# A mixer's first product as seven half-size products, and a reordered first head pair

### Which function is being tuned?

```python
# q, k, v: (2, 8, 768, 64); centroids: (8, 16, 64); everything float32
q_assign = argmax(q_n @ c_n.T); k_assign = argmax(k_n @ c_n.T)
mask = q_assign[..., :, None] == k_assign[..., None, :]
attn = softmax(where(mask, q @ k.T / 8, -1e9)) @ v
x = attn with heads merged                        # (2, 768, 512)
k = relu(xk @ w_k); x = sigmoid(xr @ w_r) * ((k * k) @ w_v)
u = x + (relu(x.T @ w_tok1) @ w_tok2).T           # token mixer
h2 = relu(u @ w_ch1) @ w_ch2                      # w_ch1: (512, 1536), w_ch2: (1536, 512)
out = u + h2
```

### What was edited?

First, the beginning of the first pair of heads is in another order. GpSimd writes the query masks of the first pair before the low key parts. The masks of the second pair are computed inside the first slot of the pipeline instead of ahead of it, the similarities of the third pair begin in slot 2 instead of slot 1, and a part of the second pair's similarities stands where seven of the dummy matmuls (`warm`) stood.

Second, `u @ w_ch1` is computed for a whole batch (768 tokens) as a 2 x 2 block product by seven products of half-size blocks: each has 6 output tiles x 2 contraction tiles x 3 passes. GpSimd makes four sums of weight quarters and the low parts of all seven weight operands, ScalarE the high parts; sums of token quarters (128 x 2 x 384) are made by VectorE for the first two and by GpSimd for the others. VectorE adds each product from PSUM to the quarters of `h2` in SBUF, and the ReLU is cut from there. The products of both batches stand ahead of all products by `w_ch2`, the last stage is unrolled where it was a loop, and the result is added in place and stored from `xt`. The high and low parts of `w_ch2` are made during the second batch's products. The allocations in SBUF and the semaphores that go with all this are left out here.

```diff
+HF2 = NF2 // 2
+PRODUCTS = 7
+MINUS, PLUS = ALU.subtract, ALU.add
...
+    def slots(first, last):
+
+        made, like = ExitStack(), ExitStack()
+        parts = [[sb(made, f"c1w{i}{n}", [P, 2, F2 // 2], F32R) for n in "hl"] for i in range(first, last)]
+        made.close()
+        whole = [[sb(like, f"c1s{i}{n}", [P, 2, F2 // 2]) for n in "hl"] for i in range(first, last)]
+        like.close()
+        return parts, whole
+
+    c1w, c1s = slots(0, 4)
+    c2w = [[sb(top, f"c2w{i}{n}", [P, NF2 // 4, DM], F32R) for n in "hl"] for i in range(4)]
...
+    second_h2 = sb(top, "second_h2", [P, NF2, S])
+    h2w = [[sb(top, f"h2w{i}{n}", [P, 4, HALF], F32R) for n in "hl"] for i in range(3)]
+    uh = sb(top, "uh", [P, 2, 2, HALF], F32R)
+    ul = sb(top, "ul", [P, 2, 2, HALF], F32R)
...
+
+    def quadrant(r, c):
+        return w_ch1[r * 2 * P:(r + 1) * 2 * P, c * F2 // 2:(c + 1) * F2 // 2].rearrange("(k p) f -> p k f", p=P)
...
+    def quarter(b, r, n):
+
+        return xt[:, b * PPB + 2 * r:b * PPB + 2 * r + 2, 1 + n * HALF:1 + (n + 1) * HALF]
+
+    def product_bank(f):
+
+        return (ps_s[:, f, 0:HALF] if f < 4 else ps_v[:, f - 4, 0:HALF])
+
+    def corner(b, r, n, f):
+
+        return h2[b][:, r * HF2 + f, n * HALF:(n + 1) * HALF]
+
+    WHOLE_OPERANDS = {0: (0, 0), 5: (1, 0), 6: (1, 1)}
+
+    def operand(b, i):
+
+        return quarter(b, *WHOLE_OPERANDS[i]) if i in WHOLE_OPERANDS else usum[:, :, :]
+
+    SUM_OF = {1: 0, 2: HF2, 3: 3 * HF2, 4: 4 * HF2, 5: 6 * HF2, 6: 7 * HF2}
+    SUMS = 8 * HF2
+
+    def operand_low(engine, g):
+        engine.wait_ge(uh_done, g + 1)
+        engine.tensor_tensor(ul[:, g % 2, :, :], operand(g // PRODUCTS, g % PRODUCTS), f32(uh[:, g % 2, :, :]),
+                             MINUS).then_inc(ul_done, 1)
+
+    def operand_sum(engine, g):
+
+        b, i = g // PRODUCTS, g % PRODUCTS
+        first, second, op = {1: (quarter(b, 1, 1), quarter(b, 0, 1), MINUS),
+                             2: (usum[:, :, :], quarter(b, 0, 0), PLUS),
+                             3: (usum[:, :, :], quarter(b, 1, 0), MINUS),
+                             4: (quarter(b, 0, 1), quarter(b, 0, 0), MINUS)}[i]
+        engine.wait_ge(ul_done, g)
+        engine.tensor_tensor(usum[:, :, :], first, second, op).then_inc(usum_done, 1)
...
     def sims_slot(p):
 
-        return 1 if isinstance(p, int) and p == 0 else 0
+        return 2 if isinstance(p, int) and p == 0 else 0
...
+            if n == N_TOK - 1:
+                sp.wait_ge(z_ready, NBLK * PPB)
+                for i, (to, r, c) in enumerate(((c1s[0][1], 0, 0), (c1s[2][0], 0, 1), (c1s[3][1], 1, 1))):
+                    sp.dma_start(to[:, :, :], quadrant(r, c)).then_inc(c1_in[i], 16)
+                sp.wait_ge(v_ready, NBLK * PPB)
+                sp.dma_start(c1s[5][1][:, :, :], quadrant(1, 0)).then_inc(c1_in[3], 16)
+
+        for j in range(NBLK):
             for t in range(PPB):
                 sp.wait_ge(result_done, GIVEN + j * PPB + t + 1)
-                sp.dma_start(out_t[j, t, :, :], result[:, t, :]).then_inc(out_done, 16)
-
-        with sp.Fori(0, NBLK) as j:
-            store(j)
+                sp.dma_start(out_t[j, t, :, :], tokens(j, t)).then_inc(out_done, 16)
...
             clear_row(0)
-            pool.wait_ge(onehot_step, 5)
+            query_masks(0, 0)
             first_key_low(0)
-            query_masks(0, 0)
             pool.wait_ge(q_zeroed, 2)
             first_query_low(0)
...
         first_parts()
+        pool.wait_ge(onehot_step, 10)
         value_parts(0, 0, 0)
...
             cut(n)
         pool.wait_ge(z_ready, NBLK * PPB)
         pool.wait_ge(mixl_done, NBLK * MIX)
-        for n in range(N_WV, N_C1):
+        for n in range(N_WV, N_TOK):
             cut(n)
+
+        def c1_sum(i, a, b, op):
+            pool.tensor_tensor(c1s[i][1][:, :, :], a[:, :, :], b[:, :, :], op).then_inc(c1_step, 1)
+
+        def c1_low(i, highs):
+            pool.wait_ge(c1_high, highs)
+            pool.tensor_tensor(c1w[i][1][:, :, :], c1s[i][1][:, :, :], f32(c1w[i][0][:, :, :]), MINUS).then_inc(c1_step, 1)
+
+        a11, a21, a22, a12 = c1s[0][1], c1s[2][0], c1s[3][1], c1s[5][1]
+        s3, s2, s1, s4 = c1s[1][1], c1s[2][1], c1s[4][1], c1s[6][1]
+        pool.wait_ge(c1_in[0], 16)
+        pool.wait_ge(c1_in[1], 16)
+        c1_sum(1, a11, a21, MINUS)
+        pool.wait_ge(c1_in[2], 16)
+        pool.wait_ge(c1_step, 1)
+        c1_sum(2, a22, s3, MINUS)
+        pool.wait_ge(c1_step, 2)
+        c1_low(1, 2)
+        c1_low(0, 2)
         pool.wait_ge(v_ready, NBLK * PPB)
-        pool.wait_ge(x2_done, GIVEN + NBLK * PPB)
-        for n in range(N_C1, N_C2):
-            cut(n)
+        c1_sum(4, a21, a22, PLUS)
+        pool.wait_ge(c1_step, 5)
+        c1_low(3, 3)
+        pool.wait_ge(c1_in[3], 16)
+        c1_sum(6, a12, s2, MINUS)
+        pool.wait_ge(c1_step, 7)
+        c1_low(2, 4)
+        c1_low(4, 5)
+        c1_low(5, 6)
+        c1_low(6, 7)
+
+        def c2_low(n):
+
+            _, hi, lo = pieces[n]
+            pool.wait_ge(w_hi, n + 1 - (N_WV - N_W1))
+            pool.tensor_tensor(lo, staged(n, lo), f32(hi), MINUS).then_inc(w_lo_pool, 1)
+
+        for g in range(2, PRODUCTS * B):
+            operand_low(pool, g)
+            if 1 <= (g + 1) % PRODUCTS <= 4:
+                operand_sum(pool, g + 1)
+            if 0 <= g - PRODUCTS - 2 < 4:
+                c2_low(N_C1 + g - PRODUCTS - 2)
...
+        def operand_high(g):
+            b, i = g // PRODUCTS, g % PRODUCTS
+            if g >= 2:
+                act.wait_ge(c_ready, HF2 * (g - 1))
+            if i in WHOLE_OPERANDS:
+                act.wait_ge(u_done, 2 * PPB * (b + 1))
+            else:
+                act.wait_ge(usum_done, 4 * b + i)
+            act.activation(uh[:, g % 2, :, :], operand(b, i), ACT.Copy).then_inc(uh_done, 1)
+
+        def keep_product(b):
+            for f in range(HF2):
+                act.wait_ge(c_ready, HF2 * PRODUCTS * b + f + 1)
+                act.activation(corner(b, 0, 0, f), product_bank(f), ACT.Copy).then_inc(kept_done, 1)
+
+        def c1_high_part(i):
+            act.activation(c1w[i][0][:, :, :], c1s[i][1][:, :, :], ACT.Copy).then_inc(c1_high, 1)
+
+        def c2_high_part(n):
+            act.wait_ge(c_ready, (PRODUCTS + n - N_C1 + 1) * HF2)
+            act.wait_ge(stage_in[n % 2], landed(n))
+            act.activation(pieces[n][1], staged(n, pieces[n][1]), ACT.Copy).then_inc(w_hi, 1)
+
+        def relu_high(j, f):
+            if j > 0:
+                act.wait_ge(h2_used, (NF2 - 1) * (j - 1) + f + 1) if f < NF2 - 1 else act.wait_ge(y_ready, PPB * j)
+            act.activation(h2w[f // 4][0][:, f % 4, :], h2[j // 2][:, f, j % 2 * HALF:(j % 2 + 1) * HALF],
+                           ACT.Relu).then_inc(h2h_done, 1)
 
         keep_turned(0)
+        act.wait_ge(z_ready, NBLK * PPB)
+        act.wait_ge(c1_in[0], 16)
+        c1_high_part(0)
+        act.wait_ge(c1_step, 1)
+        c1_high_part(1)
+        act.wait_ge(c1_in[2], 16)
+        c1_high_part(3)
         keep_h1(0)
         keep_turned(1)
-        act.wait_ge(u_done, 2 * PPB)
-        u_high(0)
+        act.wait_ge(c1_step, 5)
+        c1_high_part(2)
+        c1_high_part(4)
+        act.wait_ge(c1_in[3], 16)
+        c1_high_part(5)
+        act.wait_ge(c1_step, 7)
+        c1_high_part(6)
+        operand_high(0)
+        operand_high(1)
         keep_h1(1)
-        with act.Fori(0, NBLK - 1) as j:
-            channels(j, True)
-        channels(NBLK - 1, False)
+        for b in range(B):
+            keep_product(b)
+            for i in range(2, PRODUCTS + 2 if b < B - 1 else PRODUCTS):
+                operand_high(PRODUCTS * b + i)
+                if b > 0 and i < 6:
+                    c2_high_part(N_C1 + i - 2)
+        act.wait_ge(sum_done, SUMS)
+        for f in range(NF2):
+            if f % 4 == 0:
+                act.wait_ge(c_ready, HF2 * (PRODUCTS + 4 + f // 4 + 1))
+            relu_high(0, f)
...
                         scores(q, 1 - i, 0, half)
+                    if isinstance(p, int) and p == 0 and n == 0 and half == 1:
+                        pe.wait_ge(q_zeroed, 2)
+                        masks(1)
                     between(1 + half)
...
                 if isinstance(p, int) and p == 0 and n == 0:
+                    between(3)
                     for half in range(2):
                         spread(1, half, ps_v[:, half, :])
...
-        warm(4)
+        warm(2)
         pe.wait_ge(cblk_ready, 2)
 
         for x in range(2):
             for t in range(KC):
                 sims(0, 0, 0, x, t)
-        for x in range(2):
-            for t in range(KC):
-                sims(1, 1, 0, x, t, ps_v[:, 0, :])
+        for t in range(KC):
+            sims(1, 1, 0, 0, t, ps_v[:, 0, :])
         masks(0)
-        warm(2)
+        for t in range(2):
+            sims(1, 1, 0, 1, t, ps_v[:, 0, :])
         spread(0, 0)
         spread(0, 1, ps_v[:, 1, :])
```

(213 more changed lines are left out.)

### Where does the old version spend its time?

How to read it: one execution, slowest core, us unless ns; L and a number is a source line. 1 busy time by engine, 2 the same in 40 slices (tenths; PEclk the granted TensorE clock), 3 DMA queues, 4 the chain that set the end, 5 groups by cost and what they waited for, 6 DMA issues and landing times.

```text
span 706.0 us, 10916 instructions
## 1 busy us (share of the span) xinstructions
PE 685.3 (97%) x3765; PEld 630.2 (89%) x3765; DVE 373.4 (53%) x661; ACT 302.4 (43%) x637; POOL 213.1 (30%) x177
## 2 busy tenths in 40 slices
PE   9789999999999999999999999999999999999998
PEld 6477888888888887789999999988999999999998
DVE  4746587778778877975762534457321230230210
ACT  2535777676777776873361524211120120120210
POOL 7654766656665749100000000249000000000000
PEclk7879999999999999999999999999999999999999
DMA  7250717162542603030000000252000000000000
GB/s 227 71 154 1 176 27 202 29 173 72 130 107 50 146 12 120 30 123 28 0 0 0 0 0 1 89 181 89 1 1 24 22 0 33 11 0 33 11 11 33
DMA packets 29953, 42.69 MB, mean 60 GB/s; under 512 B 15328, under 2 KB 18144, under 8 KB 29920
## 3 DMA queue, kind: packets, MB, share of 16 engines
q1 hardware_dynamic: 29920, 42.28, 21.1%
HBM read 22.61 MB, written 3.15 MB: 36 GB/s over the span
## 4 chain that ended last, share of the span: by engine, by line
PE 82%; DVE 7%; issue 4%; POOLq 2%; ACT 2%; DMA 2%; POOL 1%; DVEq 0%; SPq 0%; ACTq 0%
PE ps_s L1081 8%; PE ps_s L1082 8%; PE ps_s L1083 8%; PE ps_v L1082 8%; PE ps_v L1081 8%; PE ps_v L1083 8%; PE ps_v L975 8%; PE ps_s L951 4%; PE ps_x L927 4%; PE ps_s L952 4%; PE ps_s L883 2%; DVE halfmax L1294 2%; PE ps_v L968 2%; PE ps_x L1081 2%; PE ps_x L1083 2%
## 5 line engine op out<-in xcount | busy, mean ns | idle before, releaser
L1294 DVE TENSOR_REDUCE halfmax<-ps_x 128x1 f32<-128x384 f32 x186 | 101.4, 553 | 59.9 <-PE ps_x L927 58.3
L582 POOL TENSOR_TENSOR plo<-whole,phi 128x768 fp32r<-128x768 f32 x42 | 76.6, 1824 | 70.0 <-ACT phi L694 69.0
L927 PE MATMUL ps_x<-k,q 128*128 128x384 f32 (+1 forms) x186 | 91.2, 493 | 4.1 <-DVE halfmax L1294 3.1
L859 ACT ACTIVATE h2h<-ps_s 128x384 fp32r<-128x384 f32 x48 | 23.6, 492 | 155.4 <-PE ps_s L1083 155.4
L975 PE MATMUL ps_v<-probs,vones 128*128 128x384 f32 x200 | 82.8, 501 | 0.1
L951 PE MATMUL ps_s<-q,k 128*128 128x384 f32 x192 | 71.3, 372 | 0.0
L1490 DVE SCALAR_TENSOR_TENSOR h2l<-ps_s,h2h 128x384 fp32r<-128x384 f32 x48 | 26.8, 557 | 74.6 <-ACT h2h L859 74.6
L952 PE MATMUL ps_s<-q,k 97*128 97x384 f32 (+1 forms) x192 | 65.8, 343 | 0.0
L1083 PE MATMUL ps_v<-h2h,c2l 128*128 128x384 f32 x192 | 64.2, 334 | 0.0
L1082 PE MATMUL ps_s<-ul,c1h 128*128 128x384 f32 x192 | 64.2, 334 | 0.0
L1082 PE MATMUL ps_v<-h2l,c2h 128*128 128x384 f32 x192 | 64.2, 334 | 0.0
(11 more groups left out here) (185 smaller groups left out, 1711.3 us busy)
## 6 DMA issues: line engine op xcount, KB each, us to landing
stage<-in_w_ch SPq DMA_DIRECT2D x8, 768.0 KB, 4.5
k<-kh SPq DMA_DIRECT2D x28, 192.0 KB, 3.3
q<-qh SPq DMA_DIRECT2D x28, 192.0 KB, 3.5
qraw<-in_q_t SPq DMA_DIRECT2D x8, 384.0 KB, 4.5
kraw<-in_k_t SPq DMA_DIRECT2D x8, 384.0 KB, 5.1
vones<-in_v SPq DMA_DIRECT2D x16, 192.0 KB, 4.1
out_t<-result SPq DMA_DIRECT2D x16, 192.0 KB, 1.9
k<-kl SPq DMA_DIRECT2D x14, 192.0 KB, 3.9
```

What stands on the lines that cost most here:

```text
L582: pool.tensor_tensor(plo[k % 2][:, :], whole[k % 2][:, :], f32(phi[k % 2][:, :]), ALU.subtract).then_inc(plo_done, 1)
L927: pe.matmul(rough_bank(q, n), q1[i][h][r, t * P:(t + 1) * P], k1[i][h][r, half * HALF:(half + 1) * HALF], start=True, stop=True).then_inc( ...
L1294: dve.tensor_reduce(halfmax[:, n // 2, n % 2:n % 2 + 1], rough_bank(q, n), AX.X, ALU.max).then_inc(halfmax_ready, 1)
```

### How long did it take before?

| what | value |
|---|---|
| time, median of 3 runs (lowest, highest) | 702.11 us (701.67, 708.86) |
| the profiled execution's own time | 707.74 us |
| its span in the profile | 706.0 us |
| PE busy | 685.3 us, 97% of the span |
| DVE, ACT, POOL busy | 53%, 43%, 30% |
| PE's share of the chain that ended last | 82% |

### What did the forecast say?

The prediction took TensorE to bound the kernel where the second part acts, and summed 702.1 - 12.5 + 0.5 + 4 - 2.5 = 691.6 us, range 686.5 to 697.5 us.

### What happened to the run time?

The kernel now needs 1.5% less time.

| | kernel before | changed kernel |
|---|---|---|
| median of 4 (lowest, highest) | 702.16 us (701.67, 708.86) | 692.62 us (692.0, 693.88) |
| ratio, 95% interval | | 0.985 (0.9823 to 0.9876) |
| profiled execution, its span | 707.74 us, 706.0 us | 693.88 us, 692.1 us |

What follows compares the result with a forecast made beforehand.

Steps and rivals of the forecast that it cites:

- Seven products for eight: Channel mixer's first product: 504 matmuls for two batches instead of 576, the 72 saved worth 12.5 us.
- The operands keep up: Channel mixer's half-size products: the next operand takes about 5 us against TensorE's 6.25 us per product; 0.5 us allowed.
- The rival: Operands take 7 us instead of 5, fourteen products stretch 0.75 us each, token mixer stalls 7 us; 707 us.
- A wait in the token mixer: Before h1's low parts: four VectorE operations beside GpSimd's take about 11 us, so TensorE waits some 4 us.
- The new beginning: First head pair: TensorE's waits of 1.5 us (one-hots) and 2.1 us (keys) shrink, counted as 2.5 us gained.

### Why the prediction came out as it did

The forecast was 691.6 us, and 692.6 us was measured. The largest term held. The total is as close as 1 us partly by luck: a cost and a gain were both sized too small, and their errors offset each other.

- **Seven products for eight, -12.5 us: held.** The forecast took 72 matmuls away at 0.174 us. The last stage, from the first product by `w_ch1` to the end, went from 202.9 to 190.3 us, 12.6 us less; with the new beginning alone it stayed at 202.8 us. This is the main cause of the measured gain.
- **The operands keep up, 0.5 us allowed for stalls: nothing was needed.** TensorE issued the 504 matmuls of the seven products of both batches in 87.4 us without a wait. The rival, in which GpSimd and VectorE hold each other up until each product stretches, didn't come: VectorE's additions there take one operand from PSUM and measured 0.552 us each, no more than with GpSimd idle (0.555 us in the last stage of the kernel before).
- **A wait in the token mixer, +4 us: mechanism right, size short.** The forecast said that VectorE's two sums and two low parts would be held up by GpSimd's long two-input operations, take 11 us, and make TensorE wait 4 us. They took 9.8 us from start to end with a copy between them, and TensorE waited 3.9 us (0.8 us at that place before). But the step counted the wait alone: behind it the next 15 matmuls ran at the low clock, nearly all 0.32 us apart instead of 0.173, another 2.1 to 2.5 us. The stage that holds it, mixer and token mixer together, grew by 5.7 us. With GpSimd's last three weight operations postponed by a single wait, on the same chip, the wait and the low clock both vanished and the kernel was 6.1 us faster than the changed one (684.45 against 690.56 us). So the hold-up is shown as the cause, and its full price is 6.1 us. The Trainium skill, "SBUF — State Buffer", section "SBUF: two separate sides", describes such a pair as an exclusive lock on shared ports that lasts a whole instruction, for a VectorE operation with two SBUF inputs against a GpSimd operation that reads SBUF. The trace agrees: VectorE's operations of this shape took 2.75 and 4.14 us instead of 0.96, each ending 0.8 us behind the GpSimd operation.
- **The new beginning, -2.5 us: undersized.** Alone it gained 5.2 us (3.0 to 7.4) on one chip. What the change in the medians leaves beside the two later stages (12.6 us gained, 5.7 lost) is less: 2.6 us in the first measurement, 4.1 us on another chip. The forecast took its 2.5 us from two waits, 1.5 us for the second pair's one-hots and 2.1 us for the third pair's keys. It passed over a third wait in the trace of the kernel before, 2.6 us ahead of the first pair's maximum rows, behind which the clock was low again (0.60 from 54 to 57 us). With the third pair's similarities put back to their old slot and pace, and VectorE's cluster choice with them, that wait returned and the kernel lost 3.7 us (694.23 against 690.56 us). So most of the start's gain comes from the place and pace of these similarities. Some 1.5 us of that wait is a VectorE operation held up by GpSimd, 2.03 us instead of 0.55, the same mechanism as in the token mixer; its share of the cost wasn't measured by itself.
- **What is open.** The start's worth is known only as some 2.6 to 5.2 us, since the same start came out differently in two profiles: a granted clock of 0.84 and 0.72 (20 to 40 and 40 to 60 us) in one, of 1.00 and 0.91 in the other, with the mixer begun 6.9 us apart. The new start, too, reached the mixer anywhere from 283.0 to 286.6 us in five profiles. What sets that wasn't tested. The masks' and GpSimd's new order weren't run by themselves.

### What carries over to other kernels?

When a change gives VectorE operations with both inputs in SBUF, look at what GpSimd does in that stretch: price each such operation at the rest of GpSimd's current operation plus about its own time, and move GpSimd's work if it isn't needed yet. Here one wait put into GpSimd's program, for parts that TensorE first uses over 40 us after they were made, was worth 6.1 us, half of what the whole seven-product scheme saves. And price a wait of TensorE of some microseconds together with the matmuls behind it at the low clock.

### What the hardware did that was not expected

- A wait of 3.9 us cost 6.1 us. TensorE had been at the full clock; after the wait its matmuls started 0.32 us apart for about 5 us, at a granted clock of 0.50 (491 to 496 us), the lower of its two levels (1.2 of 2.4 GHz), then 0.173 us again.
- GpSimd is held up too, but little: its low part took 4.21 us instead of 3.5 us where it started beside a VectorE operation that ended 0.85 us later.
- Two executions of the same start, in two kernels whose order of work differs only later, reached the mixer 6.9 us apart. A wait for a load was 1.3 us shorter in the faster one; the rest goes with the granted clock, 1.00 and 0.91 in two windows against 0.84 and 0.72.
